# A mixture of experts in units of 256 tokens, with the first weight matrix stationary

### What is the reference?

```python
def _moe_ref(x, w_in, w_out):
    h = x @ w_in
    g = np.maximum(0.01 * h, h)
    return g @ w_out

def _moe2_ref(x, modality_id, w_gate, modality_bias, w1, w2):
    logits = x @ w_gate + modality_bias[modality_id]
    e_idx = np.argmax(logits, axis=1)
    probs = np.exp(logits - logits.max(-1, keepdims=True))
    probs /= probs.sum(-1, keepdims=True) + 1e-09
    gate_w = probs[np.arange(N), e_idx]
    for e in range(E):
        mask = e_idx == e
        if not mask.any():
            continue
        h = np.maximum(x[mask] @ w1[e], 0.0)
        out[mask] = gate_w[mask, None] * (h @ w2[e])
    return out
```

### What was edited?

The tokens are worked on in twelve units of two blocks (256 tokens), all of one expert, and then in single blocks for what is left ("alone"). The first product has a 128 by 128 piece of w1 stationary and the tokens moving, 256 columns of them in a unit and 128 in a single block, so that h comes out turned: the eight transposes of a block are gone, and ScalarE's relu and VectorE's rest read the product from PSUM, in four pieces for a unit and two for a single block. The second product of a unit follows its own first product. The table has 16 runs (pairs of blocks of each expert, then single blocks of each expert) in place of 8 and is 35 blocks wide in place of 33; weights are asked for only where a later run has tokens. Blocks are gathered four ahead in place of two. The diff, cut ("-" lines that the kernel above shows are left out where they are long):

```diff
+UNITS = TOKT // 2
+AHEAD = 4
...
-        xt_bank, h_bank, ht_bank, o_bank = (bank[5], bank[6]), (bank[7], bank[0]), (bank[1], bank[2]), (bank[3], bank[4])
+        xt_bank, h_bank, o_bank = (bank[5], bank[6]), (bank[7], bank[0], bank[1], bank[2]), (bank[3], bank[4])
...
-        xt_hi = [sb(f"xt_hi{i}", [P, KT, P], F32R) for i in range(2)]
-        xt_lo = [sb(f"xt_lo{i}", [P, KT, P], F32R) for i in range(2)]
+        xt_hi = sb("xt_hi", [P, KT, 2 * P], F32R)
+        xt_lo = sb("xt_lo", [P, KT, 2 * P], F32R)
...
-        h_sb = sb("h_sb", [P, FE])
-        ht_hi = sb("ht_hi", [P, KE, P], F32R)
-        ht_lo = sb("ht_lo", [P, KE, P], F32R)
+        ht_hi = sb("ht_hi", [P, KE * 2 * P], F32R)
+        ht_lo = sb("ht_lo", [P, KE * 2 * P], F32R)
...
-            def block_up(x, count=None):
-                b, par = x.n, x.par
+            def unit_up(x, count=None, between=None):
                 count = expert_count(pe, x) if count is None else count
...
+                width, subs = (P, 1) if x.alone else (2 * P, 2)
+                pe.wait_ge(s.xt_rdy, x.n + subs)
+                at = P * x.par if x.alone else 0
+                per_piece = 512 // width
+                for f in range(KE):
+                    q, j = f // per_piece, f % per_piece
+                    if f % (KE // 2) == 0:
+                        pe.wait_ge(w1l[f // (KE // 2)], count)
+                    if between is not None and f >= 4 and j == 0:
+                        pe.wait_ge(s.acc_ev, SUB * (TT - 1) + q - 1)
                     for m in range(KT):
...
+                        for w, a in ((w1_hi, xt_hi), (w1_hi, xt_lo), (w1_lo, xt_hi)):
+                            mm = pe.matmul(h_bank[q][:, width * j:width * j + width], w[:, m, P * f:P * f + P], a[:, m, at:at + width],
+                                           start=(m == 0 and w is w1_hi and a is xt_hi), stop=(m == KT - 1 and w is w1_lo))
+                    if j == per_piece - 1:
+                        mm.then_inc(s.m1_mm, 1)
+                    if between is not None and f == 2:
+                        between()
+
+            def unit_down(x, count=None):
                 count = expert_count(pe, x) if count is None else count
...
+                width, subs = (P, 1) if x.alone else (2 * P, 2)
+                per_piece = 512 // width
+                for sub in range(subs):
+                    b = x.next(sub)
+                    if not early(b.n):
+                        pe.wait_ge(s.o_rdy, b.n - 1)
+                    for f in range(KE):
+                        if sub == 0:
+                            if f % (KE // 2) == 0:
+                                pe.wait_ge(w2l[f // (KE // 2)], count)
+                            if f % per_piece == 0:
+                                pe.wait_ge(s.ht_rdy, x.done_before(4, 2) + f // per_piece + 1)
+                        at = width * f + P * sub
                         for a, w in ((ht_hi, w2_hi), (ht_hi, w2_lo), (ht_lo, w2_hi)):
...
+                            mm = pe.matmul(o_bank[b.par][:, 0:DM], a[:, at:at + P], w[:, f, :],
+                                           start=(f == 0 and a is ht_hi and w is w2_hi), stop=(f == KE - 1 and a is ht_lo))
+                        if f == KE // 2 - 1 and sub == subs - 1:
+                            mm.then_inc(s.m2_half, 1)
+                    mm.then_inc(s.m2_mm, 1)
+
+            def pe_unit(x):
+                unit_up(x)
+                block_t(x.next(2))
+                if not x.alone:
+                    block_t(x.next(3))
+                unit_down(x)
 
             def slot(n, f):
                 cur, nxt = is_set(n + 1), is_set(n + 2)
@@ -777,34 +805,25 @@
 
 
             pe.wait_ge(s.hs_ev, FT * TT)
...
+            unit_up(Blk(0, 0), 1, between=lambda: ranks(TT - 1))
             pe.wait_ge(s.last_taken, 1)
-            block_down(Blk(0, 0), 1)
-            block_ht(1)
-            block_down(Blk(0, 1), 1)
+            unit_down(Blk(0, 0), 1)
             block_t(Blk(0, 2))
-
+            block_t(Blk(0, 3))
             pe.wait_ge(s.tab_rdy, 1)
...
+
+            with pe.Fori(0, UNITS // 2 - 1) as i:
+                pe_unit(Blk(i, 2))
+                pe_unit(Blk(i, 4))
+            pe_unit(Blk(UNITS // 2 - 1, 2))
+
+            def tail(x):
+                with pe.If(has_tokens(pe, x) > 0):
+                    pe_unit(x)
+                    if x.n < BLOCKS - 1:
+                        tail(x.next())
+
+            tail(Blk(0, TOKT))
...
+            def ids_of(x):
+                at = list_at(sp, x)
+                sp.wait_ge(s.meta_rdy, x.n - 1)
+                load_ids(x, at)
+
+            def sp_unit(x):
+                ids_of(x.next(AHEAD))
+                if not x.alone:
+                    ids_of(x.next(AHEAD + 1))
+                with sp.If(loads_next(sp, x) > 0):
+                    load_next_w1(expert_count(sp, x), next_expert(x))
+                    load_next_w2(expert_count(sp, x), next_expert(x))
...
+            def pool_unit(x):
+                gather(x.next(AHEAD))
+                if not x.alone:
+                    gather(x.next(AHEAD + 1))
+                scatter(x)
+                if not x.alone:
+                    scatter(x.next())
+
...
+            def relu(x, q):
+                act.wait_ge(s.m1_mm, x.done_before(4, 2) + q + 1)
+                act.activation(ht_hi[:, ht_of(x, q)], h_bank[q][:], ACT.Relu).then_inc(s.hth, 1)
+
+            def change_w1(x, nxt):
+                act.wait_ge(s.raw1_in, expert_count(act, nxt) * 16)
                 for h in range(2):
-                    act.wait_ge(s.m1_mm, x.n * 2 + h + 1)
+                    act.wait_ge(s.m1_mm, x.done_before(4, 2) + x.pieces() // 2 * (h + 1))
                     split_w1(h)
 
...
+            def change_w2(x):
+                act.wait_ge(s.raw2_in, expert_count(act, x) * 16)
+                act.wait_ge(s.m2_half, x.done_before(1, 1))
+                split_w2(0)
+                act.wait_ge(s.m2_mm, x.n)
+                split_w2(1)
+
+            def act_unit(x):
+                with act.If(changes(act, x) > 0):
+                    change_w2(x)
+                for q in range(x.pieces()):
+                    relu(x, q)
+                split_xt(x.next(2))
+                if not x.alone:
+                    split_xt(x.next(3))
+                after = x.next(1 if x.alone else 2)
+                with act.If(changes(act, after) > 0):
+                    change_w1(x, after)
+
...
+            def units_of_experts():
+
...
+                dve.scalar_tensor_tensor(out=odd_n[:], in0=pair_n[:], scalar=-2.0, in1=blk_n[:], op0=ALU.mult, op1=ALU.add)
...
+                sums_of = summed(both, EXPERTS, EXPERTS // 2)
...
+                return summed(sums, RUNS, PAD_E)
...
+            def rest_ht(x, q):
+                count = x.done_before(4, 2) + q + 1
+                dve.wait_ge(s.hth, count)
+                dve.scalar_tensor_tensor(out=ht_lo[:, ht_of(x, q)], in0=h_bank[q][:], scalar=0.0, in1=ht_hi[:, ht_of(x, q)].bitcast(F32),
+                                         op0=ALU.max, op1=ALU.subtract).then_inc(s.ht_rdy, 1)
...
+            def take_next(x):
+                keep_meta(x)
+                split_xt(x)
+
+            def dve_unit(x):
+                with dve.If(changes(dve, x) > 0):
+                    change_w2(x)
+                for q in range(x.pieces()):
+                    rest_ht(x, q)
+                take_next(x.next(2))
+                if not x.alone:
+                    take_next(x.next(3))
+                after = x.next(1 if x.alone else 2)
+                with dve.If(changes(dve, after) > 0):
+                    change_w1(after)
+                gated(x)
+                if not x.alone:
+                    gated(x.next())
...
+            end = units_of_experts()
+            rest_ht(Blk(0, 0), 1)
             block_offsets(end)
-            relu(1)
+            rest_ht(Blk(0, 0), 2)
+            rest_ht(Blk(0, 0), 3)
             experts_of_blocks()
-            split_ht(1)
+            block_table(end)
             gated(Blk(0, 0))
-            block_table(end)
-            split_xt(Blk(0, 2))
-            keep_meta(Blk(0, 2))
+            take_next(Blk(0, 2))
+            take_next(Blk(0, 3))
             with dve.If(changes(dve, Blk(0, 2)) > 0):
                 change_w1(Blk(0, 2))
...
+            gated(Blk(0, 1))
```

More of the change, by code:

```diff
@@ L115, in __init__, with done_before, pieces @@
         self.i, self.d = i, d
-        self.n, self.par, self.half = i * 2 + d, d % 2, i + d // 2
+        self.n, self.par, self.slot, self.half = i * AHEAD + d, d % 2, d % AHEAD, i * 2 + d // 2
+        self.alone = isinstance(i, int) and self.n >= TOKT
+        self.after = self.n - TOKT if self.alone else 0
     def next(self, k=1):
         return Blk(self.i, self.d + k)
+    def done_before(self, per_unit, per_alone):
+        if self.alone:
+            return UNITS * per_unit + self.after * per_alone
+        return self.half * per_unit
```

(196 more changed lines are left out.)

209 lines of the change are left out of this document (62 added, 147 removed).

### Where does the old version spend its time?

One profiled execution on the slowest core, in us unless ns is written; L12 is line 12 of the kernel. 1 busy time (PEld: TensorE's weight loads), 2 busy tenths in 40 slices (PEclk: granted clock), 3 DMA queues, 4 the chain that ended last, 5 costly groups with the idle time before them and its releaser, 6 DMA issues.

```text
span 907.1 us, 26035 instructions
## 1 busy us (share of the span) xinstructions
PE 838.0 (92%) x10528; PEld 741.2 (82%) x10529; DVE 566.8 (62%) x1600; ACT 350.5 (39%) x615; POOL 95.0 (10%) x99
## 2 busy tenths in 40 slices
PE   3676789999999999999999999999988999999994
PEld 3566668889888888888888888789877999999984
DVE  5969895888777877887688843354652333333343
ACT  4456136443644454345534443323411222222231
POOL 1000000000000200020001100210112222122222
PEclk9977799999999999999999999999999999999998
DMA  7944262256325551375134413436151111111104
GB/s 115 299 124 81 61 143 63 65 110 136 49 55 108 106 89 29 94 126 101 29 86 94 81 30 89 60 84 201 41 170 45 44 38 45 39 44 44 35 27 161
DMA packets 148686, 78.01 MB, mean 86 GB/s; under 512 B 112864, under 2 KB 144608, under 8 KB 148192
## 3 DMA queue, kind: packets, MB, share of 16 engines
q1 hardware_dynamic: 143632, 66.59, 33.4%
q0 software_dynamic: 4096, 9.48, 3.4%
q10 hardware_dynamic: 848, 0.39, 0.2%
HBM read 59.30 MB, written 13.21 MB: 80 GB/s over the span
## 4 chain that ended last, share of the span: by engine, by line
PE 75%; DVE 8%; DMA 5%; ACT 4%; issue 3%; SPq 3%; POOL 1%; DVEq 0%; ACTq 0%; POOLq 0%
PE bank L574 20%; PE bank L556 18%; PE bank L672 10%; PE bank L643 10%; PE bank L653 2%; PE bank L453 2%; PE bank L473 2%; PE bank L502 1%; PE bank L484 1%; PE bank L534 1%; ACT gram_d L1122 1%; PE bank L463 1%; PE bank L422 1%; PE bank L433 1%; DMA ids<-id_list 1%
## 5 line engine op out<-in xcount | busy, mean ns | idle before, releaser
L574 PE MATMUL bank<-wo_hi,g_hi 128*128 128x392 f32 x384 | 136.6, 356 | 5.9 <-DVE g_lo L1603 5.6
L574 PE MATMUL bank<-wo_lo,g_hi 128*128 128x392 f32 x384 | 131.7, 343 | 0.0
L574 PE MATMUL bank<-wo_hi,g_lo 128*128 128x392 f32 x384 | 131.5, 342 | 0.0
L556 PE MATMUL bank<-x_hi,wi_hi 128*128 128x512 f32 x288 | 120.0, 417 | 1.9 <-ACT g_raw L1199 1.4
L1199 ACT ACTIVATE g_raw<-bank 128x512 f32<-128x512 f32 x96 | 57.3, 597 | 162.0 <-PE bank L556 161.8
L1598 DVE SCALAR_TENSOR_TENSOR g_raw<-g_raw 128x512 f32<-128x512 f32 x96 | 66.0, 688 | 83.9 <-ACT g_raw L1199 83.1
L556 PE MATMUL bank<-x_lo,wi_hi 128*128 128x512 f32 x288 | 114.4, 397 | 0.0
L556 PE MATMUL bank<-x_hi,wi_lo 128*128 128x512 f32 x288 | 114.3, 397 | 0.0
L1206 ACT ACTIVATE g_hi<-g_raw 128x512 fp32r<-128x512 f32 x96 | 60.8, 633 | 112.5 <-DVE g_raw L1598 112.5
L1603 DVE TENSOR_TENSOR g_lo<-g_raw,g_hi 128x512 fp32r<-128x512 f32 x96 | 66.1, 688 | 30.1 <-ACT g_hi L1206 28.8
L574 PEld LDWEIGHTS bank<-wo_hi,g_hi 128*128 128x128 f32 x384 | 72.6, 189 | 13.0 <-issue 9.2
(11 more groups left out here) (216 smaller groups left out, 1485.5 us busy)
## 6 DMA issues: line engine op xcount, KB each, us to landing
wo_lo<-wo_lo_d SPq DMA_DIRECT2D x80, 196.0 KB, 2.6
w_raw<-in_moe_w SPq DMA_DIRECT2D x4, 1536.0 KB, 8.2
x_rows<-stage SPq DMA_DIRECT2D x24, 192.5 KB, 3.5
kq_in_rows<-in_k SPq DMA_DIRECT2D x6, 768.0 KB, 7.2
k_raw<-in_k SPq DMA_DIRECT2D x24, 192.0 KB, 5.4
vals<-in_v SPq DMA_DIRECT2D x48, 96.0 KB, 2.7
kq_in_rows<-in_q SPq DMA_DIRECT2D x6, 768.0 KB, 7.6
x_raw<-y_t SPq DMA_DIRECT2D x33, 96.0 KB, 2.4
```

What stands on the lines that cost most here:

```text
L556: mm = pe.matmul(bank[0][:], a[:, m, P * f:P * f + P], x[:, m, :], start=(m == 0 and x is x_hi and a is wi_hi), stop=(m == KT - 1 and a is ...
L574: mm = pe.matmul(acc[i][:, 0:DX], g[f % 2][:, P * i:P * i + P], w, start=(f == 0 and k == 0), stop=(f == FT - 1 and k == 2))
```

### How long did it take before?

| | |
|---|---|
| time, median of 3 runs | 905.38 us (905.09 to 909.69) |
| span of the profiled execution | 907.1 us |
| TensorE (PE) busy | 838.0 us, 92% of the span |
| VectorE (DVE) busy | 566.8 us, 62% |
| ScalarE (ACT) busy | 350.5 us, 39% |
| GpSimd (POOL) busy | 95.0 us, 10% |
| second product of the experts, L672 | 200 matmuls of each of three kinds, which is 25 blocks of 8 |
| splits of new expert weights behind 660 us | two halves of w1 and two of w2, from 876.7 us on |

### What did the forecast say?

TensorE was taken to set the experts' pace from 690 us; 693.4 + 10 x 17.7 + 16.5 + 0.3 + 4.2 ends its work at 891.4 us, not 896.7, about 5 us less: 900.0 us, between 889.0 and 912.0.

### What happened to the run time?

Faster: a run takes 1.2% less time than it did.

The changed kernel takes 895.19 us (median of 4 runs, 894.36 to 896.46) against 905.33 us of the kernel before (905.09 to 909.69): 0.988 of it, 95% interval 0.986 to 0.990, so 1.2% faster. The spans of the profiled executions are 894.4 and 907.1 us; Each belongs to the slowest run of its kernel (896.46 and 909.69 us), so the spans differ by 12.7 us and the medians by 10.1.

A forecast was written before the change was run, and what follows sets the result against it.

The forecast's parts named there:

- the price of the last block: End of the experts: the lone block's 72 matmuls of 128 columns take 7.8 or 16.5 us, the second taken as likelier.
- The unit: Experts' steady work on TensorE: a unit takes 17.7 us, 1.3 us less than two blocks; ten units give 13 us.
- the line through those of 384 and 512 columns: Units' first product: from 0.175 and 0.229 us a matmul, one of 256 columns is estimated at 0.121 us.
- The strongest way to a slower time: Units' first product: stationary changes limit 256-column matmuls to 0.14 us, eleven units lose 15 us, 915 us; slower by over 0.5%: 0.20.
- The other case named: Lone last block's first product: 128-column matmuls at 0.109 us each, as the transposes take, 7.8 us in all.
- the dear case: Lone last block's first product: a short matmul costs as much as one of 512 columns, 0.229 us, 16.5 us in all.
- The start: Start of the experts: the table comes later, partly in idle time, so steady work begins about 3 us later, at 693.4 us.
- the forecast's own terms: Table on VectorE: eleven wide operations about 0.3 us more each, some 25 small ones of 0.15 to 0.2 us; about 6.5 us later.
- The sum: Whole kernel: TensorE's work ends at 891.4 us in place of 896.7, about 5 us less, so 900.0 us.

### Why was the prediction right in direction and wrong in size?

The changed kernel takes 895.2 us in place of 905.3; 900.0 us was forecast, so about half of the gain. The main cause of the gain is that TensorE no longer turns h. It sets the pace of the experts without a gap in either kernel (30 us busy in the 30 us from 690 us on, and again 120 of 120), and the eight transposes of a block took 0.87 us. With the transposes alone put back into the changed kernel a unit took 1.79 us more and the kernel 914.5 us, 19.3 us more (about 18 us by the ratios to the kernel before on each chip). The step that failed is the price of the last block.

- **The unit, right.** A unit of 256 tokens was to take 17.7 us where two blocks took 19.04; it takes 17.63. The distance of 256-column matmuls, 0.121 us on the line through those of 384 and 512 columns, measured 0.120 us. (Unrounded, that line gives 0.120 too; and two blocks took 18.97 us in all but the first pair, so a unit saves 1.34 us.) The strongest way to a slower time, a change of the stationary operand that limits these matmuls to 0.14 us each, did not happen.
- **The lone last block, the step that failed.** Its 72 matmuls of 128 columns were taken as costing as much as ones of 512 columns, 0.229 us each or 16.5 us, as the likelier of two cases. They are 0.111 us apart, 8.01 us in all, 8.5 us less than forecast. The other case named, 0.109 us as the transposes of 128 columns take, was nearly right. With it the forecast would have been 891.3 us, 3.9 us under what was measured. The work of this block also met less in its way than before: it took 12.5 us in all, as much as the last block of the kernel before (12.4 us), where TensorE waited about 2 us at the change of expert. Nothing in the trace had spoken for the dear case: the 128-column transposes, each with its own change of the stationary operand, stood there at 0.109 us.
- **Short matmuls have a floor.** On the line through 256, 384 and 512 columns one of 128 would take about 0.066 us. With every first product cut into 128-column matmuls, they were 0.111 us apart at the full clock in every steady unit, and a unit's first product took 16.03 us in place of 8.64. So a lone block pays nearly as much for 128 tokens (8.0 us) as a unit for 256 (8.6 us), and the kernel before paid 4.13 us for it. The change lives on all but one of the 25 blocks being in units. No run has fewer than 128 columns, or short matmuls without a load of the stationary operand each, so what sets the floor is not shown. The Trainium skill, "TensorE: Matmul & The Clock Gate", section "Back-to-back issue gap", says that in a stream of weight loads and matmuls the spacing is set by both operations. The trace is in line with that, and no more: columns halved from 256 to 128 save only 0.009 us. That page's figure of about 81 ns at 128 columns is not what these float32r operands show, which is 111 ns.
- **The start, too cheap by 3.1 us.** Steady work was to begin at 693.4 us; it began at 696.5, although the code ahead of the experts, the same in both, was done 1.8 us sooner in this trace. The forecast added about 3 us to 690.4 us, where the kernel before still has the fourth block's second product ahead of it; like for like its point is 694.6 us. The table came sooner than forecast, at 670.5 us in place of 673, 3.6 us later than before (the forecast's own terms, eleven times 0.3 us and 25 times 0.15 to 0.2, add up to 7.0 to 8.3 us, not to its 6.5). What was left out is a crossing of transfers: the second expert's weights, 3 MB, are asked for at 675 us, with the gathers of the fifth and sixth block, and the one that TensorE waited for took 8.1 us from issue to landing. TensorE waited 2.5 us for it, and behind the wait the granted clock was 0.50, then 0.69, for 8 us: 48 matmuls of the second product took 10.78 us in place of 8.33. With the weights asked for only after these gathers the kernel took 891.4 us, 3.8 us less, the clock stayed at 1.00, and the first four blocks took 45.4 us, less than the 47.8 of the kernel before. That kernel has such a crossing too: there a 1 KB list of indices took 8.71 us to land beside the weights, and TensorE waited 2.2 us for the gather behind it. The trace that the forecast was made from showed it.
- **The end.** The kernel before asks for 3 MB of weights that no block needs, at its end. With these requests alone left out it took 905.2 us, 0.9986 of the kernel as it was (interval 0.9968 to 1.0003), so this part of the change gives about 0.3% at most. In the two traces the time behind the last matmul is 9.1 us after and 10.4 before, and it is 9.0 in that of the kernel before without the requests.
- **The sum.** TensorE's work was forecast to end at 891.4 us and ended at 885.3: 3.1 us later by the start, 8.5 us sooner by the lone block, 0.7 us sooner by ten units. The range of 889 to 912 us held the time, and faster was the likeliest of the three. That the forecast came no further off is partly luck: the last block priced 8.5 us too dear and the start 3.1 us too cheap took from each other. Of the 10.1 us gained, ten units give 13.4, the first four blocks take back 3.7, and the last block gives nothing; the 0.4 us left over is less than the two traces differ in code that both kernels share (1.8 us).

How much of the start's loss (3.7 us more than before for the first four blocks) is due to the table alone is not settled. With the table made 5.6 us later still, the kernel took 899.5 us against 896.0 us for the changed kernel on the same chip, roughly 3.5 us more: a later wait for the table makes the next wait, and the work at the low clock, shorter.

### What carries over to other kernels?

Where TensorE is busy without a gap, count distances between matmuls, not columns: let the product be born in the layout that the next one needs, and give the stationary operand enough columns to move past it, since from 256 to 128 columns float32r matmuls here hardly get cheaper (0.120 and 0.111 us). Price a short matmul by the nearest row with the same number of columns and its own weight load, even if that row is a transpose. Before moving a large load to a new place, look which small gather runs beside it, and count the start of a stage between points where the same work is done.

### What did the runs show of the hardware?

- Float32r matmuls with a load of the stationary operand each are 0.229 us apart at 512 columns, 0.174 at 384, 0.120 at 256, and 0.111 at 128, at the granted clock 1.00 (2.4 GHz). At 0.50 (1.2 GHz) those of 128 columns are 0.206 us apart.
- Transposes of 128 columns (float32, the identity moving) are 0.109 us apart at 1.00, eight in 0.87 us.
- A gather of 128 rows took 8.1 us from issue to landing beside 3 MB of weights, against a median of 3.1 us over 660 to 700 us in the same trace. In the kernel before, a 1 KB list of indices took 8.71 us beside them, against 1.69 us for the one before it.
- After TensorE stood idle for 2.5 us the clock fell to 0.50 and was back at 1.00 from 692 us on. With a wait of 8.0 us before the second unit it fell at the wait (0.65 from 676 to 680 us, 0.50 to 684), and was at 0.99 from 684 us on, 4 us into the next work. In the run with 128-column matmuls it stayed at 0.50 from 660 to 680 and from 690 to 720 us, with TensorE busy for all of both.
